# Token ids by an integer mask, rows marked on two engines, and a small gather ahead of the large ones

## What was changed

`place // 128` is no longer found by comparing each place with 13 bounds and adding up: the places are reduced to int32, an integer `and` with -128 gives 128 times the column, and a subtraction gives the row. `col0` holds the multiples of 128 as integers, and one `is_equal` marks the columns. VectorE marks the rows of tiles 0 to 7; ScalarE marks those of tiles 8 to 11, with a Square and then a Relu for each tile (`relu(1 - (row - row_no)^2)`), ahead of its first three weight casts. GpSimd gathers 16 rows of `w_out` (row 0 each time) into the last tile of `x_sorted`, after the last attention output, and waits for them before it waits for `tokid`.

```diff
@@ -61,6 +61,8 @@
     AHEAD = 3
     W2_LATER = 2
     GATE_LAG = 3
+    BY_DVE = 8
+    REHEARSED = 16
     EARLY = NT - 4
     WP = F2 // E
     LAST2 = NCH * FT - 2
@@ -94,6 +96,7 @@
 
         ident = sb("ident", [P, P])
         tokid = sb("tokid", [P, NT], U32)
+        some_row = sb("some_row", [P, 1], U32)
         off_i = sb("off_i", [1, E], I32)
         shift = sb("shift", [P, 1])
 
@@ -155,14 +158,14 @@
         above_b = sb("above_b", [P, NT, E], BF16, at=small_mem)
         exp_sum = sb("exp_sum", [P, NT], at=small_mem)
         gate = sb("gate", [P, 2, NT], at=small_mem)
-        place_f = sb("place_f", [P, NT], at=small_mem)
+        place_i = sb("place_i", [P, NT], I32, at=small_mem)
         place_of = sb("place_of", [P, NT, E], at=small_mem)
-        col0 = sb("col0", [P, NT + 1], at=small_mem)
-        past_col = sb("past_col", [P, NT, NT + 1], at=small_mem)
+        col0 = sb("col0", [P, NT], I32, at=small_mem)
         in_col = sb("in_col", [P, NT, NT], at=small_mem)
-        col = sb("col", [P, NT], at=small_mem)
+        col = sb("col", [P, NT], I32, at=small_mem)
         row = sb("row", [P, NT], at=small_mem)
         row_no = sb("row_no", [P, P], at=small_mem)
+        off_row = sb("off_row", [P, NT, P], at=small_mem)
         in_row = sb("in_row", [P, NT, P], BF16, at=small_mem)
         tile_no = sb("tile_no", [P, NT, NT], at=small_mem)
         token_no = sb("token_no", [P, 1], at=small_mem)
@@ -241,6 +244,9 @@
         above_ready = sem("above_ready")
         row_ready = sem("row_ready")
         rows_ready = sem("rows_ready")
+        off_row_ready = sem("off_row_ready")
+        late_rows_ready = sem("late_rows_ready")
+        rehearsed = sem("rehearsed")
         ids_ready = sem("ids_ready")
         id_done = sem("id_done")
         x_stored = [sem(f"x_stored{u}") for u in range(UN)]
@@ -611,7 +617,7 @@
                 if t == B:
                     f = dict(allow_small_or_imprecise_dtypes=True)
                     pool.iota(rank_no[:], pattern=[[-1, E]], base=E, channel_multiplier=0, **f).then_inc(consts, 1)
-                    pool.iota(col0[:], pattern=[[P, NT + 1]], base=0, channel_multiplier=0, **f).then_inc(consts, 1)
+                    pool.iota(col0[:], pattern=[[P, NT]], base=0, channel_multiplier=0, **f).then_inc(consts, 1)
                     pool.iota(row_no[:], pattern=[[1, P]], base=0, channel_multiplier=0, **f).then_inc(consts, 1)
                     pool.iota(token_no[:], pattern=[[0, 1]], base=0, channel_multiplier=1, **f).then_inc(consts, 1)
                     for b in range(B):
@@ -626,6 +632,13 @@
                 pool.tensor_tensor(w2_l[:, j % STG], wst2[:, j % STG], w2_h[:, j % 2].bitcast(F32),
                                    ALU.subtract).then_inc(w2l_ready, 1)
 
+            pool.memset(some_row[:], 0).then_inc(consts, 1)
+            pool.wait_ge(consts, 10)
+            pool.wait_ge(o_done, NT)
+            pool.indirect_dma_start(
+                out=x_sorted[0:REHEARSED, NT - 1, :], out_offset=None, in_=w_out,
+                in_offset=bass.IndirectOffsetOnAxis(ap=some_row[0:REHEARSED, :], axis=0)).then_inc(rehearsed, 16)
+            pool.wait_ge(rehearsed, 16)
             for u in range(UN):
                 pool.wait_ge(x_stored[u], 16 * (NT // UN))
             pool.wait_ge(tokid_ready, 1)
@@ -750,6 +763,15 @@
                 act.wait_ge(first_done, unit + 1)
                 ge(act, second_done, unit - 1)
                 act.activation(h_h[:, j % 2], bank[:, j % 4, 0:WIN], ACT.Relu).then_inc(hh_ready, 1)
+
+            act.wait_ge(consts, 9)
+            act.wait_ge(row_ready, 1)
+            for t in range(BY_DVE, NT):
+                act.activation(off_row[:, t], row_no[:], ACT.Square, bias=row[:, t:t + 1],
+                               scale=-1.0).then_inc(off_row_ready, 1)
+            for t in range(BY_DVE, NT):
+                act.wait_ge(off_row_ready, t - BY_DVE + 1)
+                act.activation(in_row[:, t], off_row[:, t], ACT.Relu, bias=1.0, scale=-1.0).then_inc(late_rows_ready, 1)
 
             w1_high(0, 0)
             w1_high(1, 1)
@@ -999,16 +1021,15 @@
             dve.wait_ge(places_done, 1)
             dve.tensor_tensor(place_of[:], psPos, one_hot[:], ALU.mult).then_inc(route_step, 1)
             dve.wait_ge(route_step, 3)
-            dve.tensor_reduce(place_f[:], place_of[:], AX.X, ALU.add).then_inc(route_step, 1)
+            with nc.allow_low_precision(reason="whole numbers below 4096"):
+                dve.tensor_reduce(place_i[:], place_of[:], AX.X, ALU.add).then_inc(route_step, 1)
             dve.wait_ge(route_step, 4)
-            dve.tensor_tensor(past_col[:], col0[:, :].rearrange("p (a e) -> p a e", a=1).to_broadcast([P, NT, NT + 1]),
-                              place_f[:, :].rearrange("p (t a) -> p t a", a=1).to_broadcast([P, NT, NT + 1]),
-                              ALU.is_le).then_inc(route_step, 1)
+            dve.tensor_scalar(col[:], place_i[:], -P, None, ALU.bitwise_and).then_inc(route_step, 1)
             dve.wait_ge(route_step, 5)
-            dve.tensor_reduce(col[:], past_col[:, :, 1:], AX.X, ALU.add).then_inc(route_step, 1)
-            dve.wait_ge(route_step, 6)
-            dve.scalar_tensor_tensor(row[:], col[:], -float(P), place_f[:], ALU.mult, ALU.add).then_inc(row_ready, 1)
-            dve.tensor_tensor(in_col[:], past_col[:, :, 0:NT], past_col[:, :, 1:], ALU.subtract).then_inc(route_step, 1)
+            dve.tensor_tensor(row[:], place_i[:], col[:], ALU.subtract).then_inc(row_ready, 1)
+            dve.tensor_tensor(in_col[:], col0[:, :].rearrange("p (a e) -> p a e", a=1).to_broadcast([P, NT, NT]),
+                              col[:, :].rearrange("p (t a) -> p t a", a=1).to_broadcast([P, NT, NT]),
+                              ALU.is_equal).then_inc(route_step, 1)
             dve.wait_ge(row_ready, 1)
 
             def mark_rows(t0, t1):
@@ -1020,10 +1041,10 @@
                     ALU.is_equal).then_inc(rows_ready, t1 - t0)
 
             mark_rows(0, 4)
-            dve.wait_ge(route_step, 7)
+            dve.wait_ge(route_step, 6)
             dve.tensor_tensor(ids[:, :, 0], in_col[:], tile_no[:], ALU.mult)
             dve.tensor_scalar(ids[:, :, 1], in_col[:], token_no[:, 0:1], None, ALU.mult).then_inc(ids_ready, 1)
-            for t in range(4, NT, 4):
+            for t in range(4, BY_DVE, 4):
                 mark_rows(t, t + 4)
             dve.wait_ge(id_done, 1)
             dve.tensor_copy(tokid[:], psId).then_inc(tokid_ready, 1)
@@ -1261,7 +1282,10 @@
             keep_awake(pe, 8)
             pe.wait_ge(ids_ready, 1)
             for t in range(NT):
-                pe.wait_ge(rows_ready, t + 1)
+                if t < BY_DVE:
+                    pe.wait_ge(rows_ready, t + 1)
+                else:
+                    pe.wait_ge(late_rows_ready, t - BY_DVE + 1)
                 for v in range(2):
                     i = pe.matmul(psId, in_row[:, t], ids[:, t, v], start=t == 0 and v == 0, stop=t == NT - 1 and v == 1)
             i.then_inc(id_done, 1)
```

## What the kernel has to compute

```python
x = attn(q, k, v, lam)                      # [1536, 512]
logits = x @ w_gate                         # 8 experts
expert_idx = np.argmax(logits, axis=1)
probs = softmax(logits); gate_w = probs[arange(N), expert_idx]
for e in range(8):
    mask = expert_idx == e
    h = np.maximum(x[mask] @ w1[e], 0.0)    # 512 -> 1024
    y[mask] = gate_w[mask, None] * (h @ w2[e])
h = y @ w_in                                # 512 -> 2048
out = (h - np.tanh(h)) @ w_out
```

## Baseline

| | us |
|---|---|
| median of 3 runs (lowest, highest) | 529.34 (528.69, 530.26) |
| the profiled execution, its own time | 529.97 |
| its span in the profile | 528.2 |
| mean granted TensorE clock of the span | 0.993 |
| TensorE busy / VectorE busy / ScalarE busy / GpSimd busy | 510.6 / 361.3 / 263.4 / 317.9 |

### Profiler output for the unedited kernel

How to read it: one execution, slowest core, us unless ns; L and a number is a source line. 1 busy time by engine, 2 the same in 40 slices (tenths; PEclk the granted TensorE clock), 3 DMA queues, 4 the chain that set the end, 5 groups by cost and what they waited for, 6 DMA issues and landing times.

```text
span 528.2 us, 11152 instructions
## 1 busy us (share of the span) xinstructions
PE 510.6 (97%) x4001; PEld 455.4 (86%) x4002; DVE 361.3 (68%) x546; ACT 263.4 (50%) x486; POOL 317.9 (60%) x261
## 2 busy tenths in 40 slices
PE   5999989999999999999999999999999999999994
PEld 4899889999999999999888888888888888888883
DVE  7455555744544536455499999979987766997781
ACT  1344526765666656666455554545443444443431
POOL 4866147645545455455589898968754454865543
PEclk9999989999999999999999999999999999999998
DMA  8787548767777777784530000001100000100002
GB/s 312 279 282 262 190 138 259 244 201 238 201 232 237 192 235 215 218 237 143 193 129 0 2 1 1 0 1 40 40 2 0 1 0 1 60 22 1 0 1 79
DMA packets 32411, 64.57 MB, mean 122 GB/s; under 512 B 3696, under 2 KB 7792, under 8 KB 32368
## 3 DMA queue, kind: packets, MB, share of 16 engines
q1 hardware_dynamic: 30448, 57.71, 34.4%
q0 software_dynamic: 1920, 6.29, 3.5%
HBM read 57.69 MB, written 6.29 MB: 121 GB/s over the span
## 4 chain that ended last, share of the span: by engine, by line
PE 92%; DMA 2%; DVE 1%; POOL 1%; ACT 1%; issue 1%; SPq 0%; ACTq 0%
PE bank L325 27%; PE bank L327 27%; PE bank L326 27%; PE bank L1186 3%; PE bank L1161 2%; PE bank L1172 2%; PE bank L1207 1%; DMA qk_in<-in_qk_t_dram 1%; PE bank L352 1%; DMA x_sorted<-token_rows,tokid 1%; PE bank L1198 1%; PE bank L1214 1%; POOL w_l L626 0%; PE bank L1276 0%; PE bank L1371 0%
## 5 line engine op out<-in xcount | busy, mean ns | idle before, releaser
L626 POOL TENSOR_TENSOR w_l<-wst,w_h 128x512 fp32r<-128x512 f32 x64 | 86.9, 1359 | 78.9 <-ACT w_h L747 78.8
L675 POOL TENSOR_SCALAR big<-h_sq 128x512 uint8<-128x512 f32 x48 | 80.4, 1674 | 35.8 <-ACT h_sq L833 35.5
L689 POOL TENSOR_TENSOR g_l<-g,g_h 128x512 fp32r<-128x512 f32 x46 | 60.8, 1322 | 43.6 <-ACT g_h L843 43.6
L325 PE MATMUL bank<-wo_h,g_h 128*128 128x512 f32 x192 | 75.5, 393 | 0.1
L327 PE MATMUL bank<-wo_l,g_h 128*128 128x512 f32 x192 | 75.2, 391 | 0.0
L326 PE MATMUL bank<-wo_h,g_l 128*128 128x512 f32 x192 | 74.6, 389 | 0.0
L327 PE MATMUL bank<-x_l,win_h 128*128 128x512 f32 x188 | 74.3, 395 | 0.0
L325 PE MATMUL bank<-x_h,win_h 128*128 128x512 f32 x188 | 73.9, 393 | 0.0
L326 PE MATMUL bank<-x_h,win_l 128*128 128x512 f32 x188 | 73.7, 392 | 0.0
L325 PE MATMUL bank<-xs_h,w_h 128*128 (+1 forms) x256 | 70.8, 277 | 0.8 <-DVE xs_l L1055 0.8
L325 PE MATMUL bank<-h_h,w_h 128*128 128x232 f32 x256 | 70.3, 275 | 0.0
(11 more groups left out here) (153 smaller groups left out, 1109.0 us busy)
## 6 DMA issues: line engine op xcount, KB each, us to landing
wst<-in_w_dram SPq DMA_DIRECT2D x128, 256.0 KB, 2.9
qk_in<-in_qk_t_dram SPq DMA_DIRECT2D x12, 512.0 KB, 5.8
kv_in<-in_kv_dram SPq DMA_DIRECT2D x12, 512.0 KB, 4.7
win<-in_w_in_dram SPq DMA_DIRECT2D x8, 512.0 KB, 4.6
wo<-in_w_out_dram SPq DMA_DIRECT2D x8, 512.0 KB, 7.5
token_rows<-x_sb SPq DMA_DIRECT2D x12, 256.0 KB, 4.4
x_sorted<-token_rows,tokid POOLq DMA_INDIRECT x12, 4.1
out_dram<-rows,tokid POOLq DMA_INDIRECT x12, 3.1
```

What stands on the lines that cost most here:

```text
L325: pe.matmul(dst, lh, rh, start=start, stop=False, skip_group_check=True)
L626: pool.tensor_tensor(w2_l[:, j % STG], wst2[:, j % STG], w2_h[:, j % 2].bitcast(F32), ALU.subtract).then_inc(w2l_ready, 1)
L675: pool.tensor_scalar(big[:, f % 2], h_sq[:, f % 2], T * T, None, ALU.is_ge).then_inc(big_ready, 1)
L689: pool.tensor_tensor(g_l[:, f % 2], g[:, f % 2], g_h[:, f % 2].bitcast(F32), ALU.subtract).then_inc(gl_ready, 1)
```

## Timing with the edit

The kernel needs nearly the same time, 0.23% less.

| | before | after |
|---|---|---|
| median (lowest, highest) of 20 runs each, us | 530.12 (528.69, 533.09) | 528.48 (527.63, 531.43) |
| ratio after / before, 95% interval | | 0.9977 [0.9966, 0.9988] |
| the profiled execution, its own time | 529.97 | 530.74 |
| its span | 528.2 | 528.9 |

The ratio says 0.23% less time, which is 1.2 us of 530.12; the medians lie 1.6 us apart. The kernel is faster, by less than the 1.8 us of the forecast.

A forecast was written before the change was run, and what follows sets the result against it. Bound taken: the chain VectorE ids, TensorE list, 40 keep_awake passes, with the gathers beside it. About 2 us saved if the clock holds (six in ten), 0.7 if it falls, were weighed to 527.5 us, range 526.3 to 529.0.

The forecast's parts named there:

- if the clock holds: Before the first expert product: TensorE's clock stays full through keep_awake, so the gathers are the limit; about 2 us saved.
- six in ten: Chance given that the clock holds around keep_awake, because the gaps between the short id matmuls get smaller.
- if it falls: TensorE's clock drops as before, keep_awake still ends last before the first gathered tile, and only 0.7 us remain.
- The ids 0.7 us earlier: Between place sums and id list: 0.5 us saved by the mask, about 0.2 by moving a mark group to ScalarE.
- The second gather as the limit: At full clock, the second gather starts at about 71.3 instead of 72.59 us and lands 3.6 later, near 74.9.
- about 2 us saved: At the second gathered tile, clock held: landing near 74.9 us, where TensorE began on that tile at 77.14.
- The start warmed by the small gather: On GpSimd, between ids and first large gather: a start of 0.91 us, if warmed, gives back some 0.6 us.
- The feared way to a loss: ScalarE's eight steps outlast VectorE's, weight casts start late, clock falls longer: end at 530.3 us; slower by over 0.3%: 0.07.

The follow-up runs named there:

- a first repeat: The changed kernel run once more with no edit; ratio to the kernel before 0.9972 [0.9955, 0.9989], median 528.73 us.

## Review

### Why the forecast was too large

**The main cause of the gain.** The list of token ids is ready 0.87 us sooner after the place sums (3.46 us instead of 4.33), so the gathers start sooner. The integer mask alone, without ScalarE's share and without the small gather, brought the ids 0.48 us forward and took 0.9969 [0.9949, 0.9989] of the old kernel's time, so the mask carries the gain, or most of it. At a held clock the expert products begin soon after the first two gathered tiles have landed, each some 3.5 us after its gather starts, and so they follow the gathers. Between two executions of the old and the new order that both kept their clock, the first product starts 0.93 us sooner without the small gather (11.87 against 10.94 us after the start of the place sums) and another 0.19 us sooner with it (10.75): 1.12 us. Between two that both had the small gather it is 0.84 us (11.59 against 10.75). The timed runs give 1.2 us (ratio 0.9977 of 530.12), and a first repeat 1.5 (0.9972 of 530.47). That the first number is so near 1.12 is in part luck: the last stage, the dense pair, adds nothing (265.28 to 265.34 us everywhere), but the experts' stage between scatters by 1.1 us from one execution to the next, without counting one whose clock fell.

**The forecast.** It was 527.5 us against 529.34, 1.8 us less, weighed from about 2 us if the clock holds (six in ten) and 0.7 us if it falls. The measured median, 528.48 us, came down from an old kernel that now had 530.12.

**The ids 0.7 us earlier: right, and a little small.** 0.5 us from the mask was forecast and 0.48 us measured; 0.2 us from ScalarE's share was forecast and it was 0.39, since VectorE's later marks fell by 0.60 us and TensorE's last id matmuls grew by 0.21.

**The second gather as the limit when the clock holds: right in most executions.** Its transfer was put at 3.6 us and took 3.48 in the changed kernel, and the chain of waits runs through it in five of the seven profiled executions whose clock held there. In the changed kernel without the small gather the chain runs through the first gather's transfer (3.47 us), and in the old kernel with the small gather through the 40 passes of keep_awake (4.57 us), the matmuls that nobody reads. Those passes were put at 4.65 us for a full clock.

**The step that failed: "about 2 us saved" when the clock holds.** That number compared a new execution that keeps its clock with one old execution that lost it. The old order keeps its clock too in some runs: with the small gather added to the old kernel, the 40 passes of keep_awake took 4.57 us instead of 6.20, and the first product came 11.59 us after the start of the place sums, not 12.83. With keep_awake lengthened by three matmuls ahead of the ids it came at 11.87, so 0.96 us of the about 2 were the old execution's fallen clock. Among 58 timed runs of the old kernel 38 had a mean clock of 0.995 or less, and 20 did not. So the price of a fall could be credited only in so far as the change makes falls rarer. Like with like the saving at the first product is 0.84 to 1.12 us, not 2. The Trainium skill, "TensorE: Matmul & The Clock Gate", Part 1 (the HAM clock gate), says that the gate's observation does not begin with the kernel and that the same kernel therefore differs from run to run. The counts agree in that the mean clock differs between runs of one kernel; they do not show why.

**The clock's own share: six in ten was near, its price is open.** Of 32 runs of the changed kernel 7 had a mean clock of 0.995 or less. The mean does not say where the clock fell, and the bound was chosen after the runs were seen; of the profiled executions, the one with a fall at 70 us has 0.993, one with a fall at 89 us 0.994, and the six without one 0.996 to 0.998. Sorted by that bound, the old kernel's means are 530.83 us (38 runs) and 529.81 (20), the changed kernel's 529.61 (7) and 528.61 (25): 1.2 us apart in either group. Fewer runs at a low clock could add (38/58 - 7/32) x 1.0 = 0.4 us to that in the difference of means. But the test of that did not confirm it: with three more keep_awake matmuls in the old kernel, and the ids as late as before, only 4 of 12 runs had the low clock, and the time was 1.0008 [0.9987, 1.0029] of the old kernel's. This interval does not exclude 0.4 us either; it leaves at most 0.7.

**The start warmed by the small gather: wrong in size.** Some 0.6 us was forecast. The pause before the first gather went from 0.91 to 0.84 us and the gather from 1.17 to 1.06: 0.18 us. Without the small gather the changed kernel took 528.23 us, with it 528.73 beside it on the same chip, no difference that the runs can tell.

**The feared way to a loss did not come.** ScalarE's eight marking steps were to run past VectorE's. In the changed kernel's profile they end at 68.65 us, 0.30 us before the end of TensorE's last id matmul, and TensorE waits for none of them.

**What the forecast did not have: a wait behind the start.** In six of the eight profiled executions TensorE waits for the seventh gathered tile, the longer the transfer takes beside the weights: 0.2 to 0.4 us where it takes 4.6 to 4.8 us, and 1.1, 1.3 and 1.8 us where it takes 5.4, 5.7 and 6.2. In the profiled execution of the changed kernel it waited 1.8 us, ran at 1.2 GHz from 89 to 92.5 us, and was later at stage 3, the dense pair, than the old one (190.96 against 190.08 us after the start of the place sums). It looked like a gain given back, but two old-order variants waited 1.1 and 1.3 us there too. With eight instead of six gathers ahead of GpSimd's first subtraction this wait was gone, but another of 0.9 us stood in its place, and the time was about the same (528.63 against 528.73 us); so what the wait costs is not shown by it.

**What stays open.** The mask alone brings the ids 0.48 us forward and its runs gained more than those 0.5 us, as much as the whole change. Rarer falls of the clock (4 of 12 runs) and a shorter wait for the seventh tile (0.2 us, against 1.1 and 1.3 in the two old-order executions that kept their clock) could both be the rest; no run separates them, and one of the changed kernel's own executions waited 1.8 us. Nor can the intervals of about 0.2% to either side say whether ScalarE's share (0.39 us in the traces) arrives in the time. In the traces without the small gather it is there at the first product (10.94 against 11.31 us after the start of the place sums) and no longer at stage 3 (188.30 against 188.33).

### What to carry to other kernels

Before a gain is worked out from one trace, ask whether the cost in it is there in every run: a clock fall of 3 us in one profiled execution is worth its price only times the share of runs that have it. Compare traces in the same clock state, from a point ahead of the change to a point behind it: the steps of the changed part repeat to some hundredths of a microsecond (the ids came after 3.45 or 3.46 us in all four executions with the whole marking change). What arrives further on does not: the last stage began after 187.92 to 188.80 us in three of them, and after 190.96 in the fourth, so the size of a small gain still needs the timed runs. Moving a transfer's request earlier is worth what the next wait behind it allows, and the engine that requests it may then collide with others.

### What the runs showed of the hardware

- A subtraction of VectorE with both inputs in on-chip memory (128x512, median 0.69 us) showed 3.29 us in one execution when GpSimd did two such subtractions back to back (2.54 us), and ended 0.56 us after them. Its longest in the kernel before was 0.94 us. The Trainium skill, "SBUF — State Buffer", section "Who interferes with whom", says that a VectorE instruction with two SBUF inputs and a GpSimd instruction that reads SBUF contend for a shared port pair, and that this is an exclusive lock. The trace agrees in that VectorE's subtraction ended only behind both of GpSimd's; why it came last though it started 0.19 us before them, the trace does not show.
- The first indirect gather after a pause of GpSimd's of some 16 us took 1.17 us, and 1.06 after a small one 8 us earlier; most of the ones right behind it take 0.95. The pause between the ids and the first gather hardly depends on it (0.91 and 0.84 us).
- The 256 KB gathers land about 3.5 us after their start at the beginning. The longest of the twelve, beside the weight loads, took 4.6 to 6.4 us, depending on the execution.
- The clock differs between runs of one kernel: a mean clock of 0.995 or less in 66% of the old kernel's runs and 22% of the changed kernel's. The fall at 70 us stands in the one profile of the old kernel, and in neither of the two old-order variants' profiles.
